# Preparing the first chunk inside attention's last steps, and pairing output blocks

### What is the reference?

```python
scores = q @ k.T / sqrt(64)                  # 4 batches x 8 heads, 576 x 576
scores = where(scores >= max(scores) - tau, scores, -1e9)
x = softmax(scores) @ v                      # 2304 tokens x 512
x = x / sqrt(mean(x * x, -1) + 1e-6) * rms_g
x = (silu(x @ w_gate) * (x @ w_val)) @ w_out     # 512 -> 1536 -> 512
y = (silu(x @ w_gate2) * (x @ w_val2)) @ w_out2
```

### What does the change do?

The first chunk gets buffers of its own (`first_x`, `first_work`, in the memory of ring slot 2 and the output weights, which are filled later). Its load is issued in step 11; squares and sums are taken in steps 11 to 13; the token sums use spare columns of the transposes' bank in step 13; the reciprocal roots go through DRAM to all partitions in step 14, as for the later chunks, in place of the diagonals; four of eight normalisations stand in step 15, the others at the head of a new VectorE queue `front()`. Unit 0's first seven products stand between the transposes and value products of steps 16 and 17. The first two weight parts are spilled, and their successors loaded, from steps 16 and 17 on. The loop of attention steps ends at step 9, so steps 10 to 17 are unrolled. In units that make no weight parts the output blocks stand in pairs (twos or threes), and some normalising for later chunks moves within units 3 and 4.

```diff
+LOAD_AT, SUMS_AT = 11, 13
...
-PLACES = ({"first": (0, 0, 1, 1, 2, 3, 5, 6), "middle": (2, 3, 5, 6, 8, 9, 11, 12),
-           "last": (3, 5, 8, 9, 10, 11, 13, 13)},
-          {"first": (-1, -1, -1, -1, -1, -1, 2, 3, 4, 5, 6, 7), "middle": tuple(range(2, 14)),
-           "last": (3, 5, 7, 8, 9, 10, 11, 12, 12, 13, 13, 13)})
+PLACES = ({"first": (0, 0, 1, 1, 2, 3, 5, 6), "making": (2, 3, 5, 6, 8, 9, 11, 12),
+           "middle": (3, 3, 6, 6, 9, 9, 12, 12), "last": (3, 3, 6, 6, 10, 10, 13, 13)},
+          {"first": (-1, -1, -1, -1, -1, -1, 2, 3, 4, 5, 6, 7), "making": tuple(range(2, 14)),
+           "middle": (2, 2, 4, 4, 6, 6, 8, 8, 10, 10, 12, 12),
+           "last": (3, 3, 3, 6, 6, 6, 10, 10, 10, 13, 13, 13)})
...
+FRONT_AT = {(PAIRS, 0): 0, (PAIRS, 4): 1, (PAIRS, 5): 2, (PAIRS, 7): 3, (PAIRS + 1, 0): 4,
+            (PAIRS + 1, 3): 5, (PAIRS + 1, 6): 6}
+FRONT_HI = {(PAIRS - 1, 8): 0, (PAIRS, 3): 1, (PAIRS, 4): 2, (PAIRS, 5): 3, (PAIRS, 6): 4, (PAIRS, 7): 5,
+            (PAIRS + 1, 0): 6}
+FRONT_SQUARES = {(LOAD_AT, 5): 0, (LOAD_AT, 7): 2, (LOAD_AT + 1, 0): 1, (LOAD_AT + 1, 2): 3}
+FRONT_SUMS = {(LOAD_AT + 1, 1): 0, (LOAD_AT + 1, 3): 1, (LOAD_AT + 1, 5): 2, (LOAD_AT + 1, 6): 3,
+              (LOAD_AT + 1, 8): 4, (LOAD_AT + 2, 1): 5}
+FRONT_NORM = {(PAIRS - 1, 1): (0, 0), (PAIRS - 1, 3): (0, 1), (PAIRS - 1, 5): (1, 0), (PAIRS - 1, 7): (1, 1)}
+FRONT_PARTS = {(PAIRS - 1, 1): (0, 0), (PAIRS - 1, 2): (0, 1), (PAIRS - 1, 3): (0, 2), (PAIRS - 1, 4): (0, 3),
+               (PAIRS, 6): (1, 0), (PAIRS, 7): (1, 1), (PAIRS, 8): (1, 2), (PAIRS + 1, 0): (1, 3)}
...
-            with eng.Fori(1, PAIRS // 2 - 1) as i:
+            with eng.Fori(1, LOAD_AT // 2) as i:
...
             def step(s, par, half, at):
+                if at == LOAD_AT:
+                    for i in range(2):
+                        sp.wait_ge(s_x1[i], 48 * KT + 1)
+                    load_x(0)
...
-                if at == PAIRS - 1:
-                    sp.wait_ge(s_stack[1], STACKS * (PAIRS // 2))
-                    sp.wait_ge(s_k_lo, PAIRS - 1)
-                    sp.wait_ge(s_scores, TILES * (PAIRS - 1))
-                    for i in range(2):
-                        sp.wait_ge(s_x1[i], 48 * KT + 1)
-                    load_x(0)
+                if at == SUMS_AT + 1:
+                    spread_rstd(0)
+                if at in (PAIRS, PAIRS + 1):
+                    weights_ahead(at - PAIRS)
...
-            for par in range(2):
-                sp.wait_ge(s_x1[par], 48 * (PAIRS // 2) + 1)
-            for half in range(2):
-                weights_ahead(half)
...
             def step(s, par, half, at):
-                    if at == PAIRS and t == NORM_SLOTS[0]:
-                        pe.wait_ge(s_mask, TILES * PAIRS + SLOTS)
-                        pe.wait_ge(s_sq_sum, 6)
-                        token_sums(0).then_inc(s_ss0, 1)
-                    if at == PAIRS and t == NORM_SLOTS[1]:
-                        pe.wait_ge(s_diag, 1)
-                        spread_rstd(1, range(0, 3))
-                        spread_rstd(2, range(3, 6)).then_inc(s_bc0, 1)
+                    if (at, t) in FRONT_AT:
+                        product(0, 0, FRONT_AT[at, t])
...
+            def front():
+                dve.wait_ge(s_tr, GROUPS * (PAIRS - 1))
+                input_lo(0, 0)
+                normalise_next(0, 1, 2)
+                normalise_next(0, 1, 3)
+                normalise_next(0, 0, 2)
+                normalise_next(0, 0, 3)
+                for n in range(6):
+                    difference(0, n)
+                input_lo(0, 1)
+                input_lo(0, 2)
+                sum_two(0, 0)
+                difference(0, 6)
+                difference(0, 7)
+                input_lo(0, 3)
+                input_lo(0, 4)
+                sum_three(0, 0)
+                input_lo(0, 5)
+                quadrant(0, 0, 1)
+                input_lo(0, 6)
+                for i in range(4):
+                    part_lo(1, i)
+                quadrant(0, 0, 2)
+                for i in range(4):
+                    part_sum(2, i)
+                out_rows_lo(0, 0)
+                quadrant(0, 0, 3)
+                out_rows_lo(0, 1)
+                part_lo(2, 0)
+                part_lo(2, 1)
```

More of the change, by code:

```diff
@@ L107, in build @@
         psum = ctx.enter_context(nc.psum_tensor("psum", [P, 8, 512], F32))
-        w_ring = sb("w_ring", [P, RING, 7, 2, 2 * P], F32R)
+        with ExitStack() as early:
+            first_x = sb("first_x", [P, KT, CT], F32, early)
+            sb("first_gap", [P, 7 * 2 * 2 * P - KT * CT], F32, early)
+            first_work = sb("first_work", [P, KT, CT], F32, early)
+        last_slot = sb("w_ring2", [P, 7, 2, 2 * P], F32R)
+        wo_hi = sb("wo_hi", [P, 2, 2, DM], F32R)
+        wo_lo = sb("wo_lo", [P, 2, 2, DM], F32R)
+        w_ring = [sb(f"w_ring{i}", [P, 7, 2, 2 * P], F32R) for i in range(RING - 1)] + [last_slot]
         w_raw = sb("w_raw", [P, 2, KT, 2 * P], F32)
@@ L166, in build, with x_of, work_of @@
         h_raw = sb("h_raw", [P, 4, HT], F32)
+        h_hi = sb("h_hi", [P, 2, 2, CT], F32R)
+        h_lo = sb("h_lo", [P, 2, 2, CT], F32R)
+        x_diff = sb("x_diff", [P, 3, 2, HT], F32)
+        x_raw = sb("x_raw", [P, KT, CT], F32)
+        stage = sb("stage", [P, KT, CT], F32)
+        def x_of(K):
+            return first_x if K == 0 else x_raw
+        def work_of(K):
+            return first_work if K == 0 else stage
         q0_raw = probs[1][:, 0:2 * S].rearrange("p (h s) -> p h s", h=2)
@@ L349, in out_done, with factor @@
             return s_of, (FU - 1) * (U // FU) + U % FU + 1
[L352 to L361, removed]
+        def factor(K, i):
+            x = x_of(K)
+            if i in (0, 1):
+                return x[:, 0:2, i * HT:(i + 1) * HT]
+            if i in (2, 6):
+                return x[:, 2:4, (i // 6) * HT:(i // 6 + 1) * HT]
+            if K == 0:
+                return first_work[:, i - 2, :].rearrange("p (k t) -> p k t", k=2)
             return x_diff[:, i - 3, :, :]
@@ L448, in load_x, with spill, fill, spread_rstd @@
                     sp.dma_start(x_raw[:, :, :], y1_tokens[:, :, c * CT:(c + 1) * CT]).then_inc(s_x, 16)
+            def spill(half):
+                sp.wait_ge(s_w_lo, 4 * (part_number(half) + 1))
+                src = w_ring[half % RING][:, :, :, :].rearrange("p i a n -> p (i a n)").bitcast(F32)
+                sp.dma_start(w_parts[part_number(half)], src).then_inc(s_spill[half % RING], 16)
+            def fill(half):
+                old = half - RING
+                sp.wait_ge(s_prod, half_done(old))
+                if made(old):
+                    sp.wait_ge(s_spill[old % RING], 16 * uses(old, made))
+                source = half - (half // (2 * FU)) % CHUNKS * 2 * FU
+                sp.wait_ge(s_spill[source % RING], 16 * uses(source, made))
+                dst = w_ring[half % RING][:, :, :, :].rearrange("p i a n -> p (i a n)").bitcast(F32)
+                sp.dma_start(dst, w_parts[part_number(half)]).then_inc(s_fill[half % RING], 16)
+            def spread_rstd(K):
+                sp.wait_ge(s_r1, 16 * (K + 1))
+                sp.dma_start(work_of(K)[:, 1, :], r1.rearrange("t p -> (t p)").partition_broadcast(P)).then_inc(s_rstd_all, 16)
+            def weights_ahead(half):
+                if half >= 2 * UNITS:
+                    return
+                if made(half):
+                    spill(half)
+                    load_next_part(half)
+                else:
+                    fill(half)
             load_part(0)
@@ L620, in transposes @@
                     tr = pe.transpose(psum[:, t_bank(at, g), i * P:(i + 1) * P], pr[:, col:col + P], ident[:, :])
+                if at == SUMS_AT and g == 4:
+                    pe.wait_ge(s_sq_sum, 6)
+                    tr = token_sums(0, T_BANK, P)
                 tr.then_inc(s_tr, 1)
@@ L656, in weighted_values, with token_sums @@
                 mm.then_inc(s_pv, 1)
-            def token_sums(bank):
+            def token_sums(K, bank, col):
                 for t in range(CT // P):
-                    mm = pe.matmul(psum[:, bank, t:t + 1], stage[:, 0, t * P:(t + 1) * P],
+                    mm = pe.matmul(psum[:, bank, col + t:col + t + 1], work_of(K)[:, 0, t * P:(t + 1) * P],
                                    ones[:, 0:1], start=True, stop=True)
                 return mm
[L665 to L670, removed]
+            emptied = []
@@ new lines, in bank_free, with product @@
+            def bank_free(q):
+                if q >= 2:
+                    where, count = emptied[q - 2]
+                    pe.wait_ge(where, count)
+            def product(U, a, pos):
+                K, u = divmod(U, FU)
+                q = slot(U, a, pos)
+                half = 2 * U + a
+                bank_free(q)
+                if q == 0:
+                    pe.wait_ge(s_mask, TILES * PAIRS + SLOTS)
+                if pos == 0 and made(half):
```

(152 more changed lines are left out.)

260 lines of the change are left out of this document (78 added, 182 removed).

### Where does the old version spend its time?

How to read it: one execution, slowest core, us unless ns; L and a number is a source line. 1 busy time by engine, 2 the same in 40 slices (tenths; PEclk the granted TensorE clock), 3 DMA queues, 4 the chain that set the end, 5 groups by cost and what they waited for, 6 DMA issues and landing times.

```text
span 1222.1 us, 18966 instructions
## 1 busy us (share of the span) xinstructions
PE 1148.4 (94%) x6584; PEld 997.9 (82%) x6584; DVE 786.3 (64%) x1663; ACT 555.9 (45%) x1023; POOL 245.6 (20%) x297
## 2 busy tenths in 40 slices
PE   4899999997869989999999999999999999999997
PEld 3666666665558978999999999889989999899996
DVE  5788788786767767654575446777866545654542
ACT  4787777776545333442233222454334322432222
POOL 4787787785700000000000000000000000000000
PEclk9999999998989999999999999999999999999999
DMA  6444444443176647562737543397666745555431
GB/s 164 90 115 120 107 116 116 106 116 91 31 258 238 236 178 273 233 247 82 288 138 268 217 171 138 120 344 251 226 246 226 259 153 209 179 194 223 152 131 51
DMA packets 79333, 216.92 MB, mean 177 GB/s; under 512 B 27680, under 2 KB 42016, under 8 KB 70048
## 3 DMA queue, kind: packets, MB, share of 16 engines
q1 hardware_dynamic: 79104, 215.71, 52.0%
q10 hardware_dynamic: 160, 0.30, 0.1%
HBM read 148.93 MB, written 58.20 MB: 169 GB/s over the span
## 4 chain that ended last, share of the span: by engine, by line
PE 79%; DVE 7%; ACT 4%; DMA 4%; issue 3%; POOL 2%; SPq 1%; DVEq 0%; POOLq 0%
PE psum L722 13%; PE psum L723 12%; PE psum L724 12%; PE psum L620 7%; PE psum L641 5%; PE psum L591 4%; PE psum L763 4%; PE psum L764 4%; PE psum L761 4%; PE psum L749 4%; PE psum L748 4%; PE psum L747 4%; ACT probs_t L877 3%; DVE h_raw L1242 1%; DMA r<-rstd 1%
## 5 line engine op out<-in xcount | busy, mean ns | idle before, releaser
L722 PE MATMUL psum<-xs,w_ring 128*128 128x384 f32 x1008 | 346.6, 344 | 23.7 <-DVE three_sum L1242 6.0
L723 PE MATMUL psum<-xs,w_ring 128*128 128x384 f32 x1008 | 343.1, 340 | 0.0
L724 PE MATMUL psum<-xs,w_ring 128*128 128x384 f32 x1008 | 341.7, 339 | 0.0
L722 PEld LDWEIGHTS psum<-xs,w_ring 128*128 128x128 f32 x1008 | 190.4, 189 | 47.8 <-DVE silu L1242 11.7
L723 PEld LDWEIGHTS psum<-xs,w_ring 128*128 128x128 f32 x1008 | 190.5, 189 | 8.2
L724 PEld LDWEIGHTS psum<-xs,w_ring 128*128 128x128 f32 x1008 | 190.6, 189 | 0.0
L983 ACT ACTIVATE h_hi<-h_raw 128x384 fp32r<-128x384 f32 x144 | 75.6, 525 | 249.8 <-DVE h_raw L1273 136.3
L1130 DVE TENSOR_REDUCE neg_max<-psum 128x1 f32<-128x576 f32 x144 | 108.6, 754 | 61.7 <-PE psum L591 61.6
L591 PE MATMUL psum<-k_stack,q_stack 128*128 128x288 f32 (+2 forms) x672 | 128.2, 322 | 17.9 <-DVE q_stack L1117 10.1
L972 ACT ACTIVATE silu<-silu 128x384 f32<-128x384 f32 x108 | 56.5, 523 | 171.6 <-DVE silu L1242 171.6
L620 PE MATMUL psum<-ident,probs 128*128 128x128 f32 x656 | 110.2, 290 | 22.4 <-ACT probs_t L877 20.8
(11 more groups left out here) (91 smaller groups left out, 1681.4 us busy)
## 6 DMA issues: line engine op xcount, KB each, us to landing
w_ring<-w_parts SPq DMA_DIRECT2D x48, 1792.0 KB, 7.4
w_parts<-w_ring SPq DMA_DIRECT2D x24, 1792.0 KB, 6.8
wo_raw<-wo SPq DMA_DIRECT2D x36, 512.0 KB, 7.8
k_raw<-kT SPq DMA_DIRECT2D x30, 288.0 KB, 4.5
q_stack<-q_split SPq DMA_DIRECT2D x60, 144.0 KB, 2.5
w_raw<-wg SPq DMA_DIRECT2D x12, 512.0 KB, 7.9
w_raw<-wv SPq DMA_DIRECT2D x12, 512.0 KB, 8.2
y<-stage SPq DMA_DIRECT2D x3, 1536.0 KB, 7.2
```

The costliest lines, as they stand in the source:

```text
L722: pe.matmul(dst, w_hi, x_hi, start=(fresh and k == 0), stop=False, skip_group_check=True)
L723: pe.matmul(dst, w_hi, x_lo, start=False, stop=False, skip_group_check=True)
L724: mm = pe.matmul(dst, w_lo, x_hi, start=False, stop=(k == 1), skip_group_check=True)
```

### How fast was the old version?

| | us |
|---|---|
| time, median of 3 runs (1222.16 to 1222.64) | 1222.53 |
| the profiled execution: its own time | 1224.25 |
| the profiled execution: its span | 1222.1 |
| TensorE matmul busy (94%) | 1148.4 |
| TensorE weight load busy (82%) | 997.9 |
| VectorE busy (64%) | 786.3 |
| ScalarE busy (45%) | 555.9 |
| GpSimd busy (20%) | 245.6 |

### What happened to the run time?

The kernel now needs 2.6% less time.

The changed kernel takes 1191.72 us (median of 4 runs, 1190.15 to 1193.09) against 1222.59 us of the kernel before in the same comparison: a ratio of 0.9744, with a 95% interval of 0.9728 to 0.9759, or 30.9 us less. The spans of the profiled executions are 1191.3 and 1222.1 us.

What follows compares the result with a forecast made beforehand. Between attention and the first layer's first unit, a serial chain of waits, no engine, was taken as the bound. Removing about 31 us of waits, less 8 us charged, left about 23 us: 1199 us, range 1189 to 1212 us.

Steps and rivals of the forecast that it cites:

- The sum for the passage: Between attention and the first layer's first unit: about 31 us of waits removed, 8 us charged, about 23 us left.
- three waits of 31 us: ScalarE on the first chunk's load 6.28 us; diagonals through splits some 15; third weight part's load 10.21; all leave the path.
- a charge of 8: 8 us for seven products among steps 16 and 17's waiting work, VectorE's queue there, and squares and sums delaying steps 11 to 15.
- the weight loads no longer queue behind the last stores: After attention: the third weight part's load, 10.21 us behind attention's last stores, was to leave the path.
- the third wait: After attention: the load of the third weight part, queued behind the last stores, takes 10.21 us more.
- Pairing output blocks removes no work: matmuls follow at their usual distance with or without a switch.: In units with paired output blocks: no work saved by pairing; its risk is three products in a row outrunning VectorE.
- The feared return of 0.69 us: Slower case: 0.69 us at each of four product triples, about 13 first-layer and chunk-closing units, 36 us, about 1235; slower 0.04.

### Why the prediction held in its time and not in its reasons

The kernel became 30.9 us faster, from 1222.6 to 1191.7 us, where 23 us, 1199 us and a range of 1189 to 1212 us had been forecast. The main cause is the early preparation of the first chunk, with what the diff does to the loads around it, worth about 19 us; two side effects of the diff, which the forecast did not price, add about 15 us, and the pairing of output blocks takes about 3 us away.

The split goes by medians. The kernel before with nothing but 64 unused bytes ahead of `xs` took 1217.3 us (5.4 less); with each of ScalarE's two copies that begin the split of a unit's output weights moved ahead of a SiLU as well, 1208.2 us (9.2 less again). The changed kernel with the old places of output blocks took 1188.9 us, a further 19.2 us less, and the two kernels run alike from the second chunk on: from the first sum of unit 6 to that of unit 35 they take 669.24 and 669.29 us, where the kernel before takes 682.22 and the changed kernel 671.05. So these 19 us lie in attention, the passage to the first layer and the first chunk. With the new places it is 1191.7 us.

**The sum for the passage: three waits of 31 us, less a charge of 8.** The mechanism was right, the size somewhat high: 23 us for 19, and the 19 hold a gain that is not in this sum. Two of the three waits left. The load of the first chunk no longer holds up ScalarE: the lead (by how much the same event comes earlier than before the change) goes from -4.83 to 1.82 us between the fifth and sixth tile of step 15. Normalising, spreading and most of what follows left the stretch between the last tile and unit 0's first sum, where the lead grows from 4.10 to 20.50 us; as some of attention now runs behind that sum, 17.18 us of this are left at unit 1.

**The step that failed there: "the weight loads no longer queue behind the last stores", so the third wait leaves the path.** It came back as another load in the same queue, at about half its price. The raw part loaded at 347.29 us took 14.16 us with DMA busy to 0.99 and 1.03 in the windows around it, VectorE waited 4.5 us for it where it had waited 8.5 us for the third part, and the lead fell from 17.18 us at unit 1 to 11.80 at unit 2. The wait of the kernel before, among VectorE's waits from 330 to 470 us:

```profile
DVE w_sum L1298 <- DMA w_raw<-wg: 8.5, 1, 8.5
```

Issuing the load ahead of the 1.8 MB spill before it removed this wait, but the output weights' load behind the spill became the next one (13.92 us), and the time was 1193.1 us, no better. Between 338 and 358 us three spills, three raw parts, the second chunk's input and the output weights are issued; changing the order of one load and one spill moved the wait and did not remove it.

**The charge of 8 us for what is inserted.** Attention paid 4.4 us of it: from the first tile of step 9 to the fifth of step 15 it took 122.7 us for 118.3. Step 12, which took in two squares and five sums, lasted 21.0 us (231.16 to 252.17) where it had lasted 18.2 (230.29 to 248.49), and about 1 us more went at step 14. No run undid this alone, and what the seven products between the transposes cost was not separated.

**What the sum left out and the trace had: the reciprocal roots of the second chunk.** In the kernel before, their store to DRAM and their spreading stood in the chain of waits between units 3 and 4 (start, us, what):

```profile
420.53 14.29 DMA r<-rstd
434.84 4.21 DMA stage<-r
```

VectorE waited 6.5 us for the spread roots and TensorE then 4.6 us. The change issues this store from ScalarE's queue and moves the normalising to the end of unit 3 and into unit 4. The roots are not there sooner (22.8 us after unit 3's first sum, where it was 19.4), but they are needed later: VectorE waits 0.6 us for them, and the lead rises from 12.26 us at unit 3 to 17.84 at unit 4. That about returns what the weight load had taken. It is read from the two traces and was not undone in a run.

**"Pairing output blocks removes no work: matmuls follow at their usual distance with or without a switch."** Right for the sum, wrong as a reading. In the kernel before, the matmuls behind a block did not follow at their usual distance: six took 1.06 us for 1.04, which is 0.24 us in a quiet unit of the second layer; in the first layer this and a wait for VectorE came to 0.50 us. Pairing alone, on the kernel before, gave 7.3 us: the second layer's unit went from 23.20 to 22.92 us, the first layer's from 23.38 to 23.23. In the changed kernel the places cost nothing any more (22.88 and 22.96 us a unit with old and new places alike), and the pairing could only lose: 1191.7 us with it, 1188.9 without. The loss is at the ends of the three first-layer chunks, where TensorE waits 2.5 us in all for VectorE's split of the hidden values with the pairs, and 0.2 us with single blocks.

**The feared return of 0.69 us at four triples in about 13 units, 36 us, did not come.** The triple that opens the chunk-closing unit of the second layer still stalls (0.89 us from one matmul to the next, where 0.17 is usual), as it did before (0.86 us) and does with the old places. Triples behind a group of blocks run on at once.

**What was not priced: ScalarE's order and the place of the buffers.** The diff splits the output weights before a SiLU that waits for VectorE, where the kernel before did it after. VectorE, which takes its instructions in order, waited 62.2 us in all for that split before the change, a row of the page; it looked like slack of an engine at 64%, yet behind it stood the sums that free the PSUM banks TensorE waits for: in a quiet unit of the first layer such a sum came late and held TensorE's next product up until 0.32 us after the matmul before it, where 0.17 is usual. Put into the kernel before, this order together with 64 bytes of padding ahead of `xs` took the interval over a chunk's end from 28.03 to 27.10 us, and the first layer's quiet unit from 23.38 to 22.88; the padding alone had left the first at 28.03 and the second at 23.15. The other is the shift of `xs` and the buffers behind it to 64 bytes past a multiple of 128 in each partition, by the sizes of the buffers declared ahead. It is worth 5.4 us in the kernel before, and taken back in the changed kernel it costs 6.3 us.

With the passage alone, at 19 us in place of 23, the time would have been about 1203 us, near the forecast. That it came out at 1191.7 us, close to the lower end of the range, is owed to effects that the forecast had not seen, and the two errors went opposite ways.

### What carries over to other kernels?

When an in-order engine waits often for a short operation of another, look at what stands behind it in its queue before calling the wait slack: here moving two short ScalarE copies ahead of a SiLU each was worth about 9 us. A load taken off the critical path came back here as another in the same full queue, so the bytes ahead of it should be counted as well as its place. And measure the period of a repeating unit in both kernels to hundredths of a microsecond: it shows gains and losses that the change was not meant to have, and that a table of places gets credit for which another line of the diff has earned.

### What did the runs show of the hardware that was not expected?

The same TensorE instructions took two different times by where their operands lie. With the buffers from `xs` on at a multiple of 128 bytes, as the weights are, a second-layer unit took 23.20 us in the kernel before and 23.16 in the changed one with its 64 bytes taken back; 64 bytes further on it took 22.96 us in both. With the weights moved by tens of kilobytes and their alignment kept, it stayed at 23.20 us. The time is lost in the matmuls behind a change between products and output blocks: the third and the fifth are followed some 10 ns late, 24 times in a second-layer unit. The shift also moved the split hidden values and VectorE's sums, so it is open which reads or writes this comes from, and no other offset was tried. The Trainium skill, page SBUF — State Buffer, section SBUF: two separate sides, says that on the engines' side only the port pair shared by VectorE and GpSimd makes an access wait, and that TensorE never waits. That pair cannot be what acts here: GpSimd runs nothing from 935 us to the end of the kernel before (0.00 us busy), and yet the place alone changes the time by 0.24 us a unit there. Whether TensorE waits for an access, against that sentence, or loses the time in another way, no run here shows.
